# Value products of each batch in one run of nine key tiles, with a new order of turns, scores and copies

**Trace summary.** How to read it: one execution, slowest core, us unless ns; L and a number is a source line. 1 busy time by engine, 2 the same in 40 slices (tenths; PEclk the granted TensorE clock), 3 DMA queues, 4 the chain that set the end, 5 groups by cost and what they waited for, 6 DMA issues and landing times.

```text
span 608.0 us, 12473 instructions
## 1 busy us (share of the span) xinstructions
PE 589.3 (97%) x3739; PEld 351.6 (58%) x3740; DVE 313.5 (52%) x658; ACT 267.1 (44%) x440; POOL 187.5 (31%) x164
## 2 busy tenths in 40 slices
PE   8899999999999999999999999999999999999994
PEld 7678787777777877768333333333485333333333
DVE  5457565657566666657324872876674211311111
ACT  4556565556566565530144444444102444444410
POOL 4686534435261900001111121122112022222223
PEclk9999999999999999999999999999999999999998
DMA  8979917262622054002999787890856798951111
GB/s 202 291 176 259 207 41 159 56 142 44 156 47 58 1 160 174 21 12 58 391 415 352 319 315 283 327 322 26 308 183 227 266 314 326 322 180 44 45 52 62
DMA packets 42636, 111.60 MB, mean 184 GB/s; under 512 B 16020, under 2 KB 16020, under 8 KB 41536
## 3 DMA queue, kind: packets, MB, share of 16 engines
q1 hardware_dynamic: 38528, 99.03, 51.4%
q0 software_dynamic: 4080, 12.22, 5.8%
HBM read 102.68 MB, written 12.06 MB: 189 GB/s over the span
## 4 chain that ended last, share of the span: by engine, by line
PE 88%; DVE 4%; issue 3%; DMA 2%; ACT 2%; POOL 1%; DVEq 0%; POOLq 0%; SPq 0%; ACTq 0%
PE psum L931 40%; PE psum L700 15%; PE psum L714 12%; PE psum L748 10%; PE psum L918 4%; PE psum L781 3%; PE psum L760 1%; PE psum L744 1%; DVE probs L1210 1%; ACT probs L1047 1%; DMA qraw<-in_q_dram 1%; PE psum L933 1%; PE psum L839 1%; DMA xraw<-moe_in,rows_in 1%; DMA xraw<-moe_in,idx_x 1%
## 5 line engine op out<-in xcount | busy, mean ns | idle before, releaser
L931 PE MATMUL psum<-w1ring,XT 128*64 x304 | 134.5, 595 | 0.8 <-ACT XT L1154 0.4
L931 PE MATMUL psum<-w2ring,HT 128*64 x336 | 133.7, 552 | 1.6 <-DVE wright L319 1.6
L933 PE MATMUL psum<-wright,XT 128*64 128x512 f32 x304 | 134.5, 595 | 0.0
L933 PE MATMUL psum<-wright,HT 128*64 128x512 f32 (+1 forms) x336 | 133.7, 552 | 0.0
L1210 DVE TENSOR_SCALAR_CACHE_REDUCE probs<-psum 128x1152 f32<-128x1152 f32 x72 | 97.6, 1357 | 62.5 <-PE psum L700 62.5
L1047 ACT ACTIVATE probs<-probs,nmax 128x1152 f32<-128x1152 f32 x72 | 90.7, 1260 | 45.6 <-DVE probs L1210 45.6
L700 PE MATMUL psum<-KT,QT 128*128 128x384 f32 x480 | 101.9, 350 | 3.0 <-DVE probs L1210 1.8
L931 PEld LDWEIGHTS psum<-w2ring,HT 128*64 128x64 f32 x336 | 45.9, 137 | 83.6 <-issue 79.5
L700 PEld LDWEIGHTS psum<-KT,QT 128*128 128x128 f32 x480 | 80.2, 188 | 15.0 <-issue 7.9
L931 PEld LDWEIGHTS psum<-w1ring,XT 128*64 128x64 f32 x304 | 40.1, 137 | 79.8 <-issue 79.8
L714 PE MATMUL psum<-ident,probs 128*128 128x128 f32 x648 | 82.0, 275 | 1.1 <-ACT probs L1047 0.6
(11 more groups left out here) (166 smaller groups left out, 602.2 us busy)
## 6 DMA issues: line engine op xcount, KB each, us to landing
w1ring<-in_moe_w_dram SPq DMA_DIRECT2D x64, 512.0 KB, 6.2
w2ring<-in_moe_w_dram SPq DMA_DIRECT2D x64, 512.0 KB
qraw<-in_q_dram SPq DMA_DIRECT2D x30, 288.0 KB, 10.1
kraw<-in_k_dram SPq DMA_DIRECT2D x14, 576.0 KB, 9.1
V<-in_v_dram SPq DMA_DIRECT2D x8, 576.0 KB, 4.0
moe_in<-zero SPq DMA_DIRECT2D x9, 256.0 KB, 3.1
wnext<-in_next_w_dram SPq DMA_DIRECT2D x1, 2304.0 KB, 16.0
out_dram<-moe_in SPq DMA_DIRECT2D x1, 2304.0 KB
```

Of the source, the lines that this page charges most:

```text
L931: pe.matmul(psum[0:GRAIN, b, 0:width], lhs[:, c * P:c * P + GRAIN], left, start=first, stop=last, skip_group_check=True)
L933: return pe.matmul(psum[GRAIN:P, b, 0:width], lhs[:, c * P + GRAIN:(c + 1) * P], wright[k][:, cols], start=first, stop=last, skip_group_ch ...
```

**Starting point.**

- median of 3 runs: 609.92 us (609.54 to 610.5)
- the profiled execution, its span: 608.0 us
- TensorE matmul busy in the span: 589.3 us (97%)
- VectorE / ScalarE busy in the span: 313.5 us (52%) / 267.1 us (44%)
- stretch of 40 to 270 us (attention): matmul busy: 229.85 of 230.00 us
- the same stretch: VectorE / ScalarE busy: 146.13 / 135.00 us
- mean granted clock of TensorE: 0.996

**Computes.**

```python
def _attn_ref(q, k, v) -> np.ndarray:
    B, H, S, D = q.shape                      # 2, 8, 1152, 64
    factor = 2
    scale = 1.0 / np.sqrt(D)
    q_pool = q.reshape(B, H, S // factor, factor, D).mean(axis=3)
    scores = scale * np.matmul(q_pool, k.transpose(0, 1, 3, 2))
    scores = scores - np.max(scores, axis=-1, keepdims=True)
    attn = np.exp(scores)
    attn = attn / (np.sum(attn, axis=-1, keepdims=True) + 1e-09)
    return np.matmul(attn, v).astype(np.float32)
```

**Patch.** The value product of a batch is no longer cut into key tiles 0 to 3 and 4 to 8, but runs over all nine at once: for batch 0 behind the last scores of the head, with the product of the shared tile right behind it, and for batch 1 at the end of the head. The turns are dealt out anew between the scores, other copies go to VectorE (8 instead of 9 of the 21 per head), and the orders of ScalarE and VectorE follow. Semaphore counts on `pv_done` change with the number of runs. The computation is the same. The diff:

```diff
--- before.py
+++ after.py
@@ -229,11 +229,10 @@
         assert (NSLOT - 2) % GROUP == 0
         UNITS = B * H
         S_BANK, T_BANK, PV_BANK, MISC = 0, 3, 6, 7
-        KEY_GROUPS = ((0, 4), (4, KT_N))
         TURNS = 3 + 2 * KT_N
-        BY_DVE = (1, 2, 4, 9, 10, 14, 15, 18, 19)
+        BY_DVE = (1, 2, 6, 9, 11, 14, 17, 20)
         N_DVE, N_ACT = len(BY_DVE), TURNS - len(BY_DVE)
-        FIRST_ORDER = (3, 4, 5, 6, 0, 1, 2) + tuple(range(7, TURNS))
+        FIRST_ORDER = (3, 4, 5, 6, 7, 0, 1, 2) + tuple(range(8, TURNS))
         X_BANK, Y_BANK, HID_BANK, HT_BANK, JUNK_BANK = 0, 1, 2, 4, 6
         YT_BANK, LG_BANK = HT_BANK, HID_BANK
 
@@ -440,7 +439,7 @@
                 if not last:
                     sp.wait_ge(kq_cut, h - 1)
                     load_kq(h + 1, 1 - par)
-                sp.wait_ge(pv_done, h * 4 - 4)
+                sp.wait_ge(pv_done, h * 2 - 2)
                 load_v(h, par)
                 store_x(h - 2)
 
@@ -729,14 +728,12 @@
                 for j in range(j0, j1):
                     turn(h, turn_no(b, j), [probs[:, t0 + i, j * P:(j + 1) * P] for i in range(FULL)])
 
-            def attend(b, h, par, group):
+            def attend(b, h, par):
 
                 u = h * 2 + b
-                j0, j1 = KEY_GROUPS[group]
-                if group == 0:
-                    pe.wait_ge(v_loaded[par], 16 * (h // 2 + 1) if isinstance(h, int) else (h - par) * 8 + 16)
-                    wait(pe, ot_copied, u)
-                for j in range(j0, j1):
+                pe.wait_ge(v_loaded[par], 16 * (h // 2 + 1) if isinstance(h, int) else (h - par) * 8 + 16)
+                wait(pe, ot_copied, u)
+                for j in range(KT_N):
                     pe.wait_ge(*copied_turn(h, turn_no(b, j)))
                     if j == KT_N - 1:
                         for i in range(2):
@@ -789,46 +786,41 @@
                     scores(h, par, MID)
                     turn_tiles(0, h, 2, 4)
                     scores(h, par, MID + 1)
-                    attend(0, h, par, 0)
+                    turn_tiles(0, h, 4, 5)
                     scores(h, par, MID + 2)
                     turn_mid(h)
                     scores(h, par, MID + 3)
-                    turn_tiles(0, h, 4, 8)
+                    turn_tiles(0, h, 5, 9)
                     scores(h, par, MID + 4)
-                    turn_tiles(0, h, 8, 9)
-                    attend_mid(h, par)
-                    attend(0, h, par, 1)
                 else:
                     turn_mid(h)
-                    turn_tiles(0, h, 0, 2)
+                    turn_tiles(0, h, 0, 1)
                     scores(h, par, MID + 1)
-                    turn_tiles(0, h, 2, 4)
+                    turn_tiles(0, h, 1, 4)
+                    scores(h, par, MID + 2)
+                    turn_tiles(0, h, 4, 5)
                     turn_back(1, h - 1)
-                    scores(h, par, MID + 2)
-                    attend(0, h, par, 0)
-                    attend_mid(h, par)
                     scores(h, par, MID + 3)
-                    turn_tiles(0, h, 4, 8)
+                    turn_tiles(0, h, 5, 9)
                     scores(h, par, MID + 4)
-                    turn_tiles(0, h, 8, 9)
-                    attend(0, h, par, 1)
-
+
+                attend(0, h, par)
+                attend_mid(h, par)
                 if not last:
                     scores(h + 1, 1 - par, MID)
-                turn_tiles(1, h, 0, 4)
+                turn_tiles(1, h, 0, 3)
                 if not last:
                     scores(h + 1, 1 - par, 0)
-                attend(1, h, par, 0)
+                turn_tiles(1, h, 3, 6)
                 if not last:
                     scores(h + 1, 1 - par, 1)
-                turn_tiles(1, h, 4, 8)
+                turn_tiles(1, h, 6, 9)
                 if not last:
                     scores(h + 1, 1 - par, 2)
-                turn_tiles(1, h, 8, 9)
                 turn_back(0, h)
                 if not last:
                     scores(h + 1, 1 - par, 3)
-                attend(1, h, par, 1)
+                attend(1, h, par)
 
             for m in range(2):
                 pe.sem_inc(hidden_done_[m], START)
@@ -1078,40 +1070,39 @@
 
             def head(h, par, last=False):
                 if isinstance(h, int) and h == 0:
-                    copy_tiles(0, h, 0)
+                    copy_tiles(0, h, 0, 1)
                     exponentiate(h, MID)
-                    copy_tiles(0, h, 2, 3)
+                    copy_tiles(0, h, 2)
                     exponentiate(h, MID + 1)
+                    copy_tiles(0, h, 4)
                     exponentiate(h, MID + 2)
                     copy_turned(h, 0)
                     safe_sums(0, h)
-                    copy_tiles(0, h, 4, 5)
+                    copy_tiles(0, h, 5, 7)
                     exponentiate(h, MID + 3)
-                    copy_tiles(0, h, 8)
-                    exponentiate(h, MID + 4)
-                    copy_mid(h)
                 else:
                     copy_turned(h, 0)
-                    copy_tiles(0, h, 0, 2, 3)
+                    copy_tiles(0, h, 0)
                     safe_sums(0, h)
+                    copy_tiles(0, h, 1, 2)
                     exponentiate(h, MID + 1)
+                    copy_tiles(0, h, 4)
                     exponentiate(h, MID + 2)
-                    copy_mid(h)
-                    copy_tiles(0, h, 4, 5)
+                    copy_tiles(0, h, 5, 7)
                     exponentiate(h, MID + 3)
-                    copy_tiles(0, h, 8)
-                    exponentiate(h, MID + 4)
+                exponentiate(h, MID + 4)
+                copy_mid(h)
 
                 copy_tiles(1, h, 0, 1)
                 safe_sums(1, h)
                 if not last:
                     exponentiate(h + 1, MID)
+                copy_tiles(1, h, 3, 4)
+                if not last:
                     exponentiate(h + 1, 0)
-                copy_tiles(1, h, 4, 5)
+                copy_tiles(1, h, 6, 7)
                 if not last:
                     exponentiate(h + 1, 1)
-                copy_tiles(1, h, 8)
-                if not last:
                     exponentiate(h + 1, 2)
                     exponentiate(h + 1, 3)
 
@@ -1223,7 +1214,7 @@
             def copy_output(b, h, last=False):
 
                 u = h * 2 + b
-                dve.wait_ge(pv_done, u * 2 + 2)
+                dve.wait_ge(pv_done, u + 1)
                 if not isinstance(u, int) or u >= 2:
                     dve.wait_ge(turned_back, u - 1)
                 if last:
@@ -1288,35 +1279,37 @@
 
             def head(h, par, last=False):
                 if isinstance(h, int) and h == 0:
-                    copy_tiles(0, h, 1)
                     maximum(h, MID)
+                    copy_tiles(0, h, 3)
                     maximum(h, MID + 1)
                     maximum(h, MID + 2)
                     copy_turned(h, 1)
                     copy_turned(h, 2)
                     invert(0, h)
+                    maximum(h, MID + 3)
                 else:
                     copy_turned(h, 1)
                     copy_turned(h, 2)
-                    copy_tiles(0, h, 1)
                     maximum(h, MID + 1)
-                    output(1, h - 1)
+                    copy_tiles(0, h, 3)
                     maximum(h, MID + 2)
                     invert(0, h)
-                maximum(h, MID + 3)
-                copy_tiles(0, h, 6, 7)
+                    output(1, h - 1)
+                    maximum(h, MID + 3)
+                copy_tiles(0, h, 6, 8)
                 maximum(h, MID + 4)
                 copy_output(0, h)
 
                 if not last:
                     maximum(h + 1, MID)
-                copy_tiles(1, h, 2, 3)
+                copy_tiles(1, h, 2)
                 if not last:
                     maximum(h + 1, 0)
+                copy_tiles(1, h, 5)
                 invert(1, h)
                 if not last:
                     maximum(h + 1, 1)
-                copy_tiles(1, h, 6, 7)
+                copy_tiles(1, h, 8)
                 if not last:
                     maximum(h + 1, 2)
                 output(0, h)
```

**Outcome.** The edit cost 2.2% of the run time.

The changed kernel takes 623.35 us (median of 4 runs, 623.3 to 623.75), the one before 609.73 us (median of 4). The ratio is 1.0216, with a 95% interval of 1.0204 to 1.0228: slower by 13.6 us. In the profiled executions the span grew from 608.0 to 621.1 us. The last product that turns the attention's result back starts at 286.11 us instead of 272.07, 14.0 us later; the expert layers behind it take 0.9 us less.

A forecast was written before the change was run, and what follows sets the result against it. TensorE bounds attention, but scores wait for VectorE's maximum: 1.9 us net a head, 11.4 us for six middle heads plus about 2 for first and last, 13 us in all. Predicted 623 us, 8 times in 10 between 614 and 628.

The forecast's parts named there:

- The mechanism: Attention stage: scores share one set of three banks, so new scores wait for VectorE's maximum once value products no longer fill between.
- The limit of 2.75 us from a single cycle: Tightest cycle before the change: 2.75 us from start to start of scores, whatever TensorE does between; only 0.19 us lost.
- The sum per head: Middle head: 1.5, 0.4 and 0.63 us lost in gaps, less 0.2 already lost, less 0.4 gained: 1.9 us net.
- The gap of only the turning back: Gap between scores holding only the turning back of ten products: 2.12 us of work against 2.75, 0.63 us lost.
- the gaps with three turns: Four gaps between scores in each middle head: 2.38 us of work against 2.75, 4 x 0.37 = 1.5 us lost.
- The switch: Scores after a run of value products take 1.24 us instead of 1.04: 0.2 us saved a run, 0.4 a head.
- ScalarE and the copies keep up: Attention stage: ScalarE and the copies were expected to keep up, by the idle time that they have.
- The other side: Maximum doesn't hold scores back, stalls stay near today's, only the 16 saved switches count: 606.5 us; chance of faster 0.09.

**Why the prediction was right.**

The forecast was 623 us, slower; measured were 623.35. The mechanism held. That the number came within 0.4 us is in part luck: waiting and saved switches were both set somewhat too low and offset each other, and the attention lost 14.0 us, of which the expert layers gave 0.9 back.

**The main cause.** The changed kernel is slower because the value products had been the work that TensorE did while VectorE took the maximum of the last scores. All scores go into the same three PSUM banks, so a new set can't start until about 2.75 us after the last one started: 1.33 us until the maximum starts, 1.36 us for it, and about 0.06 us to the next scores. With the products gathered into two long runs, six gaps of a middle head are too short: five hold only 2.1 to 2.4 us of work from start to start, the sixth, behind the shared tile's double scores, three turns instead of four. TensorE waits out the rest. Waiting grew from 0.23 to about 2.8 us a head (an estimate: the 2.38 us of the next run, and 0.4 that its short maximum still left). The run that shows it: with the maximum cut to two of three banks (0.96 instead of 1.36 us), and TensorE's work as it was, a head of the changed kernel fell from 33.86 to 31.48 us, but one of the kernel before only from 31.93 to 31.70.

**The limit of 2.75 us from a single cycle.** It was read from one place of the trace before, and held: the five gaps with 2.1 to 2.4 us of work last 2.76 to 2.88 us in the changed kernel.

**The sum per head.** Forecast were 2.3 us of added waiting less 0.4 us for two saved switches, 1.9 us net. Measured were 1.93 us net; the parts can only be estimated, from gaps that the maximum doesn't hold up: about 2.5 of added waiting less about 0.6. The gap of only the turning back lost 0.63 us, as forecast. The added 0.2 us lies in two of the gaps with three turns: in one the maximum started 1.47 us after the scores instead of 1.33, and the one behind the double scores lost about 0.49 instead of 0.37. Six middle heads gave 11.6 us (11.4 forecast), the first 1.9 and the last 0.6 (together 2 forecast, without a sum for it); 0.9 us came back in the expert layers, which the forecast didn't have and no run explains.

**Which half costs what.** With batch 0 alone in the new order the kernel took 614.16 us, with batch 1 alone 619.34. The long run is the same in both, so it isn't the run that costs: four gaps fall short around batch 1, two around batch 0. A head lost 1.47 and 0.48 us, together 1.95.

**The switch was priced a little low.** The forecast took 0.2 us for each run of value products that is saved, from the scores behind one that took 1.24 instead of 1.04 us. That sees only one side. Cutting a run of sixteen matmul instructions in two in an order without new waits cost 0.31 us a head, half of it in the transposes between the parts and half within the runs. The total rose by 3.1 us, some of it in the first head, where the same edit also moved a turn out of idle time. Two saved switches at 0.3 us also fit the estimate above. The Trainium skill says in "TensorEngine Tiling (Array Packing)", under "Key Properties", that changing the tiling mode drains TensorE. The rows agree that going between full-size products and those with 64 columns costs time, and put about 0.3 us on a run; they don't show what happens inside the engine.

**ScalarE and the copies keep up.** Between 40 and 270 us no wait of TensorE for a copy of turned probabilities was added: for those of the shared tile it was 0.9 us before and after. Computing three of the products of the turning back twice, in the gap that holds little else, cost the changed kernel 1.5 us and the one before 3.9, for 5.1 us of added work: in the changed kernel that gap was waiting, not working.

**The other side.** The forecast gave a small chance to an end near 606.5 us, which would have needed the maximum not to hold scores back. The saved switches are real gain, and an order that joins batch 0's products alone, with the shared tile's turns and the turning back of batch 1 moved in as filler between scores, shows it: 607.17 us, 0.9953 of the kernel before (0.9939 to 0.9966). The page "Perfetto Trace Analysis" of the Trainium skill advises, under "Matmuls", to rotate independent groups through different PSUM banks so that emptying one overlaps the next. Here scores, turns, value products and the turned-back result hold all eight banks, so the overlap has to come from other work of TensorE. Another division of the banks wasn't tried.

**What to carry to other kernels.**

Where a buffer is single, measure from the trace the shortest distance from one fill to the next (fill, hand over, empty, hand back) and compare it with the producer's work in every gap, the fill itself included. Whether a gap is held shows in how soon the next fill starts after the emptying ends: 0.05 to 0.07 us here where it was held, with the full maximum 0.12 us or more where it wasn't. A busy share of 52% on the emptying engine doesn't show that it sets the pace. Work that looks out of place between two fills may be the filler: before joining it into one run, add up each gap without it, and move only what leaves every gap above the limit. A saving of about 0.3 us a switch is worth having only after that.

**What the runs showed of the hardware.**

The cost of a switch is on both sides of it: four transposes between two runs of 128x64 products took 0.59 us instead of 0.44, and eight plus eight matmul instructions took 3.74 us where sixteen in one go took 3.58. And the stalls cost little beyond themselves: after a wait of 0.39 us the scores took 1.25 us to the next value product (152.79 to 154.04), and 1.22 us where no wait stood before them (134.12 to 135.34 in the same trace), with the mean granted clock at 0.998 in the changed kernel and 0.996 before.
